# Attention by halves of a query tile: 64 queries against 192 keys, four quarters of the array, denominators per group

## The chip, the cores and the metric

The kernel runs on one core of a Trainium2 chip. The core has a matrix engine (TensorE, PE in the profile; its weight loads are shown apart as PEld), VectorE (DVE), ScalarE (ACT), GpSimd (POOL) and SyncE (SP), which here only issues transfers. Every engine works through its own list of instructions in order; they wait for each other by semaphores. The metric is the device time of one execution in microseconds; lower is better.

## What is computed

Three layers in a row, in float32: sliding-window attention with a linear bias by distance (4 batches, 8 heads, 576 positions, head size 64, window 128), a dense layer pair (512 to 2048 to 512) with a clipped square between, and a routed layer that is skipped per token. The change touches the attention and, by the order of its rows, `w_in` of the dense layer.

```python
def _attn_ref(q, k, v):
    B, H, S, D = q.shape
    window = 128
    scores = 1.0 / np.sqrt(D) * np.matmul(q, k.transpose(0, 1, 3, 2))
    rel = np.arange(S)[:, None] - np.arange(S)[None, :]
    slopes = 2.0 ** (-8.0 * (np.arange(H, dtype=np.float32) + 1) / H)
    bias = slopes[:, None, None] * (-np.abs(rel).astype(np.float32))[None, :, :]
    mask = (rel >= 0) & (rel < window)
    scores = np.where(mask, scores + bias[None], -1000000000.0)
    scores = scores - np.max(scores, axis=-1, keepdims=True)
    attn = np.exp(scores)
    attn = attn / (np.sum(attn, axis=-1, keepdims=True) + 1e-09)
    return np.matmul(attn, v).astype(np.float32)
```

## The kernel before

The 4 x 576 positions are 2304 rows, cut into 18 tiles `t` of 128 queries. A window of 128 makes a query tile meet the 256 keys of its own tile and the one before it. A tile is done in two groups `g` of four heads (`g = 2t`, `2t + 1`), so there are 36 groups. A batch ends in the middle of a tile (576 is 4.5 tiles), so with a period of nine tiles some are special: `t % 9 == 0` needs 128 keys only, `t % 9 == 5` needs 192, `t % 9 == 4` has a bias table of its own.

One group goes through these steps:

- `scores(g)` on PE (L956): four heads, each 128 queries against up to 256 keys with 64 rows of the array; two heads that lie in different row halves of the array can run side by side. The results go to two PSUM banks, and groups take turns between two pairs of banks.
- `shift(g, n)` on DVE (L651): adds the bias and gives the negative row maximum `nmax`, a custom instruction and a read of its accumulator per head.
- `exps(g, n)` on ACT (L493): the exponential in place, with the row sum by an accumulator that a second instruction reads.
- `denominators(t)` on DVE (L661, L662): two small instructions that give `rden` for the eight heads of a tile, so it runs at every second group, ahead of the next group's `shift`. It waits for the last exponential of the tile.
- `scale` on POOL (L391): multiplies the four heads by `rden`.
- `turn(g)` on PE (L969): eight transposes of 128 x 128. `turned_out(g)` copies the result from PSUM to `probsT`, half on ACT (L502) and half on DVE (L670).
- `mix(g)` on PE (L986): probabilities times values, eight products that fill 64 columns of the array each, two side by side. `mixed_out(g)` on DVE (L676) copies the result to `xt_all`.

The order is written by hand as a pipeline over `i`: in step `i` each engine does its part of group `i`, and the later parts of older groups (`T_BACK = 3` groups back for `turn` and `turned_out`, `PV_BACK = 4` for `mix` and `mixed_out`). On DVE a step is: `denominators` of the tile that ended one group before, the four `shift`, `turned_out`, `mixed_out`. On PE it is `scores(i)`, `turn(i - 3)`, `mix(i - 4)`. On ACT it is the first exponential, `turned_out`, three exponentials.

From step 26 on, ACT and DVE also prepare weights for the dense layer between the groups: `w_upper` (ACT L484) and `w_lower` (DVE L633) after steps 26, 28, 30 and 32, and `split_upper` (ACT L518) and `split_lower` (DVE L696) after steps 31 and 33. When the last group is mixed, two more `w_lower` follow, and then the dense layer, whose first own instruction on DVE is the clip at L783. SP issues all loads in one fixed order: bias, pieces of `q` and `k`, values tile by tile (each waits until an older values buffer is free), and between them the dense layer's weights.

In source a PE instruction of 32-bit data is one line, but the trace shows two matmuls and two weight loads for it (transposes: one each). A record of 128 x 256 `x8` is thus four source instructions.

Of the kernel before, what the change touches and what calls it, by code (L numbers as in the profile page):

```python
# [5 lines left out]
F32 = mybir.dt.float32  # L6
# [3 lines left out]
ALU = mybir.AluOpType  # L10
# [20 lines left out]
T_BACK, PV_BACK = 3, 4  # L31
ORDER = (0, 2, 1, 3)
PZ = 4
VR = 4
SEAM = S // P
# [10 lines left out]
ROUTE_STEPS = 12  # L46
LAG = 2


def constants():  # L50
# [8 lines left out]
    base = np.empty((P, 2, 2 * P), np.float32)  # L59
    for kind, t in enumerate((1, SEAM)):  # L60
        q = P * t + np.arange(P)[:, None]
        k = P * (t - 1) + np.arange(2 * P)[None, :]
        seen = (q >= k) & (q - k < WIN) & (k >= q // S * S)
        base[:, kind] = np.where(seen, -4.0 * (q - k), MASKED)
# [10 lines left out]
def keys_from(t):  # L75

    if t % PERIOD == 0:
        return P
    return P // 2 if t % PERIOD == SEAM + 1 else 0


def blocks(t):

    return (1,) if t % PERIOD == 0 else (0, 1)
# [14 lines left out]
def build(nc, q_d, k_d, v_d, w_in, w_out, w_gs, w1, w2, cst_d, base_d, over_d, tok_d, out):  # L99
# [4 lines left out]
    with ctx:  # L104
# [17 lines left out]
        for i in range(4):  # L122
# [10 lines left out]
        xt_h, _, _ = at("xt_h", [P, KD, CT], F32R)  # L133
        xt_l, _, _ = at("xt_l", [P, KD, CT], F32R)
# [13 lines left out]
        sums, _, _ = at("sums", [P, 2, H], F32)  # L148
        rsum, _, _ = at("rsum", [P, 2, H], F32)
        rden, _, _ = at("rden", [P, 2, H], F32)  # L150
# [17 lines left out]
        bias, _, place = at("bias", [P, 2, H, 2 * P], F32, place)  # L168
        probsT, _, place = at("probsT", [P, 2, PAIRS, 4 * P], F32, place)
        assert place <= A_W + 16 * CHUNK  # L170
        v_sb, _, place = at("v_sb", [P, VR, DM], F32, A_G)
        probs, _, place = at("probs", [P, PZ, HG, 2 * P], F32, place)
        assert place <= A_G_END

# [48 lines left out]
            q_in0 q_in1 q_in2 q_in3 q_in4 q_in5 q_in6 k_in0 k_in1 k_in2 k_in3 k_in4 k_in5 k_in6 v_in0 v_in1 v_in2 v_in3 base_in bias_done  # L223
            scores_done shifted exp_done den_step scaled edge_cleared pt_done pt_act pt_dve pv_done xt_copied
# [29 lines left out]
        def columns(t):  # L254

            return slice(keys_from(t), 2 * P)
# [11 lines left out]
        def _(sp):  # L268
# [26 lines left out]
            sp.dma_start(bias[:, :, 0, :], base_d).then_inc(s["base_in"], 16)  # L295
# [898 lines left out]
```

## Time and profile before

| | |
|---|---|
| median of 3 runs | 569.74 us (568.22 to 569.96) |
| the profiled execution's own time | 569.57 us |
| its span in the trace | 567.9 us |
| busy: PE, PEld, DVE, ACT, POOL | 95%, 84%, 46%, 40%, 33% of the span |
| attention | from 6.9 us (first scores) to 134 us (last `mixed_out`) |
| dense and routed layer | from 135.4 us (first clip) to the end |

The busy shares are means over the whole span. The change concerns the first quarter of it, where the shares are quite different, so the stretches before 135 us are read by themselves: which engine the others wait for there, and how long one group takes from one `scores` (or one first exponential) to the next.

### The profile page before, as it was taken

The numbers are of one execution on the slowest core, as the hardware profiler recorded it, in microseconds if no ns is written. First come the engines' busy times: TensorE is split into PE (matmuls) and PEld (weight loads), VectorE is DVE, ScalarE is ACT, GpSimd is POOL, SyncE is SP. The second block draws the span as 40 slices with busy tenths as digits, with TensorE's granted clock in tenths as the row PEclk, the third lists the DMA queues.
The fourth block names the chain that finished last, engine by engine and source line by source line (L and its number), as shares of the span: only waits on it lengthen the run. The fifth ranks groups of instructions, "written<-read, shape, count | busy, mean of one in ns | idle before, by whom it ended". The sixth has DMA issues, their size and how long they took to land.

```text
span 567.9 us, 9728 instructions
## 1 busy us (share of the span) xinstructions
PE 539.1 (95%) x3390; PEld 475.1 (84%) x3390; DVE 262.9 (46%) x776; ACT 227.2 (40%) x585; POOL 185.8 (33%) x273
## 2 busy tenths in 40 slices
PE   4999998787999999999999999999999999999994
PEld 3677776576989899898998989989899898998984
DVE  3888787756772333423334233342333423334223
ACT  4888887755652332223322233222332223322221
POOL 5565464451432222242222322223222232222320
PEclk9999999989999999999999999999999999999997
DMA  8698211104300010200102001020010200102001
GB/s 247 218 382 317 46 55 39 37 3 175 121 1 1 1 57 2 57 0 1 55 0 56 0 0 55 0 56 0 0 55 0 56 0 0 55 2 57 1 1 58
DMA packets 19222, 32.18 MB, mean 57 GB/s; under 512 B 2017, under 2 KB 6498, under 8 KB 19186
## 3 DMA queue, kind: packets, MB, share of 16 engines
q1 hardware_dynamic: 18674, 31.65, 17.0%
q8 instruction: 19, 0.31, 0.2%
q0 software_dynamic: 512, 0.08, 0.1%
q14 instruction: 17, 0.14, 0.1%
HBM read 22.98 MB, written 8.74 MB: 56 GB/s over the span
## 4 chain that ended last, share of the span: by engine, by line
PE 87%; ACT 6%; issue 3%; DVE 2%; POOL 1%; DMA 1%; SPq 0%; DVEq 0%; ACTq 0%
PE bank L937 12%; PE bank L1025 12%; PE bank L939 12%; PE bank L938 12%; PE bank L1026 12%; PE bank L1027 12%; PE bank L969 4%; ACT probs L493 4%; PE bank L986 4%; PE bank L956 3%; PE bank L1046 3%; PE bank L1039 1%; POOL probs L391 1%; DMA k_sb<-in_k 1%; ACT probsT L502 1%
## 5 line engine op out<-in xcount | busy, mean ns | idle before, releaser
L401 POOL TENSOR_TENSOR g_l<-g_tmp,g_h 128x384 fp32r<-128x384 f32 x96 | 101.2, 1054 | 300.5 <-ACT g_h L549 284.5
L783 DVE TENSOR_SCALAR g_tmp<-bank 128x384 f32<-128x384 f32 x96 | 53.4, 557 | 191.4 <-PE bank L939 191.4
L542 ACT ACTIVATE g_tmp<-g_tmp 128x384 f32<-128x384 f32 x96 | 50.4, 525 | 224.7 <-DVE g_tmp L783 224.5
L937 PE MATMUL bank<-xt_h,win_h 128*128 128x384 f32 x384 | 130.0, 338 | 3.5 <-DVE g_tmp L788 3.5
L939 PE MATMUL bank<-xt_h,win_l 128*128 128x384 f32 x384 | 129.5, 337 | 0.0
L938 PE MATMUL bank<-xt_l,win_h 128*128 128x384 f32 x384 | 129.0, 336 | 0.0
L1025 PE MATMUL bank<-wout_h,g_h 128*128 128x512 f32 x288 | 114.0, 396 | 0.0
L1027 PE MATMUL bank<-wout_h,g_l 128*128 128x512 f32 x288 | 113.4, 394 | 0.0
L1026 PE MATMUL bank<-wout_l,g_h 128*128 128x512 f32 x288 | 113.2, 393 | 0.0
L391 POOL TENSOR_SCALAR probs<-probs,rden 128x256 f32<-128x256 f32 (+2 forms) x144 | 63.4, 465 | 53.6 <-DVE rden L662 53.6
L493 ACT ACTIVATE probs<-probs,nmax 128x256 f32<-128x256 f32 (+2 forms) x144 | 68.9, 481 | 30.0 <-DVE nmax L651 29.0
L937 PEld LDWEIGHTS bank<-xt_h,win_h 128*128 128x128 f32 x384 | 72.1, 188 | 7.6 <-issue 4.0
L788 DVE TENSOR_TENSOR g_tmp<-bank,g_tmp 128x384 f32<-128x384 f32 x96 | 53.6, 558 | 52.5 <-ACT g_tmp L542 52.5
L938 PEld LDWEIGHTS bank<-xt_l,win_h 128*128 128x128 f32 x384 | 72.1, 188 | 3.5
L549 ACT ACTIVATE g_h<-g_tmp 128x384 fp32r<-128x384 f32 x96 | 50.4, 525 | 56.8 <-DVE g_tmp L788 56.1
L939 PEld LDWEIGHTS bank<-xt_h,win_l 128*128 128x128 f32 x384 | 72.0, 188 | 0.0
L1027 PEld LDWEIGHTS bank<-wout_h,g_l 128*128 128x128 f32 x288 | 54.0, 188 | 11.6
L1025 PEld LDWEIGHTS bank<-wout_h,g_h 128*128 128x128 f32 x288 | 54.2, 188 | 9.1 <-POOL g_l L401 0.4
L1026 PEld LDWEIGHTS bank<-wout_l,g_h 128*128 128x128 f32 x288 | 54.1, 188 | 9.0
L651 DVE CUSTOM_DVE_ANT_0 probs<-bank,bias 128x256 f32<-128x256 f32 (+2 forms) x144 | 49.8, 398 | 10.2 <-PE bank L956 10.0
L956 PE MATMUL bank<-k_sb,q_sb 64*128 64x256 f32 (+2 forms) x288 | 41.0, 410 | 7.8 <-DMA k_sb<-in_k 7.8
L969 PE MATMUL bank<-cst,probs 128*128 128x128 f32 x272 | 38.8, 286 | 9.9 <-POOL probs L391 7.1
(66 smaller groups left out, 425.8 us busy)
## 6 DMA issues: line engine op xcount, KB each, us to landing
v_sb<-in_v SPq DMA_DIRECT2D x18, 256.0 KB, 2.9
out<-x_rows_sb SPq DMA_DIRECT2D x6, 768.0 KB, 3.5
win_raw<-in_w_in SPq DMA_DIRECT2D x4, 1024.0 KB, 10.7
wout_raw<-in_w_out SPq DMA_DIRECT2D x4, 1024.0 KB, 7.3
x_rows<-x_rows_sb SPq DMA_DIRECT2D x5, 769.5 KB, 5.8
q_sb<-in_q SPq DMA_DIRECT2D x1, 1536.0 KB, 10.5
k_sb<-in_k SPq DMA_DIRECT2D x1, 1536.0 KB, 13.8
q_sb<-in_q SPq DMA_DIRECT2D x1, 1280.0 KB, 6.7
```

Of the source, the lines that this page charges most:

```text
L391: nc.gpsimd.tensor_scalar(p, p, rden[:, t % 2, h:h + 1], 1.0, ALU.mult, ALU.mult).then_inc(s["scaled"], 1)
L401: nc.gpsimd.tensor_tensor(g_l[:, f % 4, :], g_tmp[:, f % 2, :], g_h[:, f % 4, :].bitcast(F32), ALU.subtract).then_inc(s["g_lo"], 1)
L493: nc.scalar.activation(p, p, ACT.Exp, bias=nmax[:, g % PZ, h:h + 1], scale=-1.0, accum_out=sums[:, t % 2, i:i + 1]).then_inc(s["exp_done"], 1)
L788: nc.vector.tensor_tensor(g_tmp[:, f % 2, :], HB[f % 2][:, 0:CT], g_tmp[:, f % 2, :], ALU.max).then_inc(s["g_done"], 1)
L937: pe.matmul(dst, ah, bh, start=(i == 0), stop=False)
L938: pe.matmul(dst, ah, bl, start=False, stop=False)
L939: last = pe.matmul(dst, al, bh, start=False, stop=end)
L956: pe.matmul(SCORES[g % 2][h % 2][:, o + cols.start:o + 2 * P], q_sb[row, pair, P * t:P * t + P], k_sb[row, pair, start:P * (t + 1)], start ...
L969: end = pe.transpose(TURN[pair][:, P * n:P * n + P], probs[:, g % PZ, h, P * b:P * b + P], ident)
L1025: pe.matmul(ACC[j][:, :], gh, wout_h[f // 4][:, f % 4, :], start=(f == 0), stop=False)
L1026: pe.matmul(ACC[j][:, :], gh, wout_l[f // 4][:, f % 4, :], start=False, stop=False)
L1027: last = pe.matmul(ACC[j][:, :], gl, wout_h[f // 4][:, f % 4, :], start=False, stop=(f == NF - 1))
```

## The change

A query tile is worked on as two halves of 64 queries. A half meets 192 keys only (its own 64 and the 128 before), so every group is 192 wide, in all tiles; the special tiles are now told apart by four kinds of bias table.

- `scores`: every head is done in two halves, and the two row halves (heads) and two column halves (queries) of the array are four quarters of 64 x 64. Heads of the second row half have their keys rolled by 64, so they take two instructions (128 and 64 keys). A group has 12 products instead of 4.
- `turn`: six transposes instead of eight; the 64 columns that are left of two heads share one. `turned_out` on DVE copies 256 columns instead of 512; on ACT it stays at 512.
- `mix`: eight products with 128 rows, 64 columns and 64 queries each, then eight with 64 rows, spread over the four quarters. Both PSUM banks are used by each group, so `mix(g)` waits for `mixed_out(g - 1)` instead of `g - 2`. `mixed_out` is two copies of 128 x 128, one step later (`MIX_BACK = 5`) and now the first thing in a DVE step.
- `denominators(g)` runs after every group, on four heads, before the next group's `shift`.
- `scale` on POOL has 192 columns in all groups; the zeroing of a margin (L387) is gone. The bias tables of later kinds are made by POOL between the first groups (`slopes`).
- Values are loaded a second time, shifted by 64 rows (`shifted_v`, 19 loads of 256 KB), and the bias base is 768 KB in three loads instead of 256 KB in one.
- The rows of `w_in` are reordered on the host to fit the new order of heads in `xt_all`.

```diff
-T_BACK, PV_BACK = 3, 4
+T_BACK, PV_BACK, MIX_BACK = 3, 4, 5
...
             def load_values(t):
-                after(sp, s["pv_done"], 2 * (t - VR + 2))
-                sp.dma_start(v_sb[:, t % VR, :], v_d[P * t:P * t + P, :]).then_inc(s[f"v_in{t % VR}"], 16)
+                after(sp, s["pv_done"], QUADS * 2 * (t - VR + 2))
+                sp.dma_start(v_sb[:, t % VR, :], v_d[P * t + HQ:P * t + HQ + P, :]).then_inc(s[f"v_in{t % VR}"], 16)
+            def load_shifted(u):
+                after(sp, s["pv_done"], QUADS * 2 * (u - VR + 1))
+                sp.dma_start(shifted_v[:, u % VR, :], v_d[P * u:P * u + P, :]).then_inc(s[f"u_in{u % VR}"], 16)
...
-            for t in range(NT):
-                scale(t)
+            def slopes(t):
+                for h in range(2, H):
+                    nc.gpsimd.tensor_scalar(bias(t, h), bias(t, h % 2), 2.0 ** (h % 2 - h), 1.0, ALU.mult, ALU.mult).then_inc(s["bias_done"], 1)
+            def scale(g):
+                pool.wait_ge(s["den_step"], 2 * g + 2)
+                for h in range(HG):
+                    p = probs[:, g % PZ, h, :]
+                    nc.gpsimd.tensor_scalar(p, p, rden[:, g % PZ, h:h + 1], 1.0, ALU.mult, ALU.mult).then_inc(s["scaled"], 1)
+            pool.wait_ge(s["base_first"], 16)
+            slopes(0)
+            pool.wait_ge(s["base_rest"], 32)
+            slopes(1)
+            for g in range(NG):
+                scale(g)
+                if g in BIAS_AFTER:
+                    slopes(BIAS_AFTER[g])
...
-            def denominators(t):
-                dve.wait_ge(s["exp_done"], H * (t + 1))
-                after(dve, s["scaled"], H * (t - 1))
+            def denominators(g):
+                z = g % PZ
+                dve.wait_ge(s["exp_done"], HG * (g + 1))
+                after(dve, s["scaled"], HG * (g - PZ + 1))
...
             def mixed_out(g):
                 t, half = g // 2, g % 2
-                dve.wait_ge(s["pv_done"], g + 1)
-                nc.vector.tensor_copy(xt_all[:, PAIRS * half:PAIRS * half + PAIRS, P * t:P * t + P],
-                                      MIXED[g % 2][:, 0:PAIRS * P].rearrange("p (a n) -> p a n", a=PAIRS)).then_inc(s["xt_copied"], 1)
+                dve.wait_ge(s["pv_done"], QUADS * (g + 1))
+                for m in range(2):
+                    nc.vector.tensor_copy(xt_all[:, PAIRS * half + m, P * t:P * t + P], MIXED[m][:, 0:P]).then_inc(s["xt_copied"], 1)
...
-                g, turned, mixed = stage(i, 0), stage(i, T_BACK), stage(i, PV_BACK)
-                done = stage(i, 1)
-                if done is not None and done % 2 == 1:
-                    denominators(done // 2)
+                g, done, turned, mixed = (stage(i, lag) for lag in (0, 1, T_BACK, MIX_BACK))
+                if mixed is not None:
+                    mixed_out(mixed)
+                if done is not None:
+                    denominators(done)
...
-                if mixed is not None:
-                    mixed_out(mixed)
...
                 after(pe, s["shifted"], HG * (g - 1))
+                for m in range(PAIRS):
+                    for qh in range(2):
+                        for r in range(2):
+                            row, q0, k0 = slice(D * r, D * r + D), P * t + HQ * qh, P * (t - 1) + HQ * qh
+                            dst, pair = SCORES[g % 2][r][HQ * qh:HQ * qh + HQ, KW * m:KW * m + KW], PAIRS * half + m
+                            parts = ((0, HQ), (HQ, HQ), (P, HQ)) if t == 0 else ((0, P), (P, HQ)) if r else ((0, KW),)
+                            for o, n in parts:
+                                at_ = (o + HQ * r) % KW
+                                end = pe.matmul(dst[:, at_:at_ + n], q_sb[row, pair, q0:q0 + HQ], k_sb[row, pair, max(k0 + o, 0):max(k0 + o, 0) + n],
+                                                start=True, stop=True)
...
             def mix(g):
...
+                after(pe, s["xt_copied"], 2 * g)
...
+                for qh in range(2):
+                    v_all = shifted_v[:, t % VR, :] if qh else v_sb[:, max(t - 1, 0) % VR, :]
+                    for h in (0, 2, 1, 3):
+                        o = P * h + HQ * qh
+                        pe.matmul(mixed(h, qh), of(v_all, h), probsT[:, z, o:o + HQ], start=(qh == 0), stop=False)
                 pe.wait_ge(s["pt_dve"], g + 1)
-                after(pe, s["xt_copied"], g - 1)
...
+                for qh in range(2):
+                    for h in range(HG):
+                        r, o = h % 2, HG * P + P * (h // 2) + HQ * qh
+                        row = slice(HQ * r, HQ * r + HQ)
+                        v_all = v_sb[row, t % VR, :] if r == qh else shifted_v[row, (t + qh) % VR, :]
+                        end = pe.matmul(mixed(h, qh), of(v_all, h), probsT[row, z, o:o + HQ], start=False, stop=(qh == 1))
+                        if qh == 1:
+                            end.then_inc(s["pv_done"], 1)
```

How this moves instructions is seen best in the built programs. On DVE, between the steps of two groups in the middle of the attention, before (L651 is `shift` with the read of its accumulator, L661 and L662 the denominators of a tile, L670 `turned_out`, L676 `mixed_out`):

```order
L661 TENSOR_SCALAR rsum<-sums 128x8
L662 RECIPROCAL rden<-rsum 128x8
L651 ISA probs,nmax<-bank,bias 128x256
L651 ISA nmax 128x1
...
L670 COPY probsT<-bank 128x512
L676 COPY xt_all<-bank 128x2x128
L651 ISA probs,nmax<-bank,bias 128x256
L651 ISA nmax 128x1
```

and after (L672 is `shift`, L682 and L683 the denominators of a group, L690 `turned_out`, L697 `mixed_out`):

```order
L697 COPY xt_all<-bank 128x128 x2
L682 TENSOR_SCALAR rsum<-sums 128x4
L683 RECIPROCAL rden<-rsum 128x4
L672 ISA probs,nmax<-bank,bias_late 128x192
L672 ISA nmax 128x1
...
L690 COPY probsT<-bank 128x256
L697 COPY xt_all<-bank 128x128 x2
L682 TENSOR_SCALAR rsum<-sums 128x4
```

The two denominator instructions, which stood ahead of every second group of `shift`, stand ahead of each, and the copies of the mixed result stand right before them.

On PE, one step in the middle of the attention, before (L956 scores, L969 transposes, L986 mix):

```order
L956 MATMUL bank<-k_sb,q_sb 128x256 x4
L969 MATMUL bank<-cst,probs 128x128 x8
L986 MATMUL bank<-probsT,v_sb 64x128 x8
L956 MATMUL bank<-k_sb,q_sb 128x192 x4
L969 MATMUL bank<-cst,probs 128x128 x8
```

and after (L978 scores, L988 and L994 transposes, L1019 and L1026 the two halves of mix):

```order
L978 MATMUL bank<-k_sb,q_sb 64x192
L978 MATMUL bank<-k_sb,q_sb 64x128
L978 MATMUL bank<-k_sb,q_sb 64x64
...
L988 MATMUL bank<-cst,probs 128x128 x4
L994 MATMUL bank<-cst,probs 128x128 x2
L1019 MATMUL bank<-probsT,v_sb 64x64 x4
L1019 MATMUL bank<-probsT,shifted_v 64x64 x4
L1026 MATMUL bank<-probsT,v_sb 64x64
L1026 MATMUL bank<-probsT,shifted_v 64x64
...
```

The step keeps its order, but has 34 products of smaller size instead of 20; the three rows of scores stand four times each.

## Rows read from the trace of the kernel before

**Rows 1.** Windows: stretch, length, busy us (instructions) by engine, clock, DMA share, GB/s
```profile
20.00:56.00 36.00, 36.00 (x375) 27.76 (x372) 30.38 (x132) 29.85 (x109) 22.06 (x51) 1.00 0.87 313
...
118.00:120.00 2.00, 1.37 (x7) 1.37 (x8) 2.00 (x11) 2.00 (x9) 2.00 (x6) 0.60 0.02 4
```

**Rows 2.** Chain that ended last, 30 to 35 us: start, length, engine, tile, line
```profile
30.48 1.06 PE bank L956 x8
31.55 1.02 PE bank L969 x8
32.57 1.02 PE bank L986 x16
33.60 0.85 PE bank L956 x8
```

**Rows 3.** ScalarE by time: the first exponential of groups 0, 5, 26 and 35
```profile
8.67 0.40 ACT L493 ACTIVATE probs<-probs,nmax 128x128 f32<-128x128 f32 x1 [6.49 <-DVE nmax L651]
...
20.19 0.51 ACT L493 ACTIVATE probs<-probs,nmax 128x256 f32<-128x256 f32 x1
...
83.55 0.51 ACT L493 ACTIVATE probs<-probs,nmax 128x256 f32<-128x256 f32 x1 [0.90 <-DVE nmax L651]
...
119.55 0.50 ACT L493 ACTIVATE probs<-probs,nmax 128x256 f32<-128x256 f32 x1
```

**Rows 4.** ScalarE by time, a group of 192 keys: start, length, [idle before]
```profile
35.61 0.46 ACT L493 ACTIVATE probs<-probs,nmax 128x192 f32<-128x192 f32 x1 [0.83 <-DVE nmax L651]
...
36.07 0.58 ACT L502 ACTIVATE probsT<-bank 128x512 f32<-128x512 f32 x1
36.55 0.44 ACT L493 ACTIVATE probs<-probs,nmax 128x192 f32<-128x192 f32 x1
...
37.42 0.44 ACT L493 ACTIVATE probs<-probs,nmax 128x192 f32<-128x192 f32 x1
...
39.77 0.44 ACT L493 ACTIVATE probs<-probs,nmax 128x192 f32<-128x192 f32 x1
```

**Rows 5.** VectorE by time, the same groups
```profile
35.02 0.20 DVE L662 RECIPROCAL rden<-rsum 128x8 f32<-128x8 f32 x1
35.21 0.36 DVE L651 CUSTOM_DVE_ANT_0 probs<-bank,bias 128x192 f32<-128x192 f32 x1
...
36.33 0.69 DVE L670 COPY probsT<-bank 128x512 f32<-128x512 f32 x1
36.93 0.41 DVE L676 COPY xt_all<-bank 128x256 f32<-128x256 f32 x1
...
40.33 0.17 DVE L661 TENSOR_SCALAR rsum<-sums 128x8 f32<-128x8 f32 x1 [0.47 <-ACT probs L493]
40.54 0.20 DVE L662 RECIPROCAL rden<-rsum 128x8 f32<-128x8 f32 x1
40.73 0.42 DVE L651 CUSTOM_DVE_ANT_0 probs<-bank,bias 128x256 f32<-128x256 f32 x1
```

**Rows 6.** TensorE by time: nine products of eight columns, the first and the last
```profile
235.26 0.18 PE L1058 MATMUL bank<-oneh,upper 128*128 128x8 bf16 x1
...
235.43 0.22 PE L1056 MATMUL bank<-oneh,ones 128*128 128x8 bf16 x3
```

**Rows 7.** ScalarE by time: the first exponential of groups 27, 31 and 32
```profile
87.76 0.51 ACT L493 ACTIVATE probs<-probs,nmax 128x256 f32<-128x256 f32 x1 [1.14 <-DVE nmax L651]
...
102.78 0.51 ACT L493 ACTIVATE probs<-probs,nmax 128x256 f32<-128x256 f32 x1 [1.10 <-DVE nmax L651]
...
107.83 0.51 ACT L493 ACTIVATE probs<-probs,nmax 128x256 f32<-128x256 f32 x1 [1.76 <-DVE nmax L651]
```

**Rows 8.** VectorE by time: weight work after groups 26 and 31
```profile
86.66 0.73 DVE L633 TENSOR_TENSOR win_l<-win_raw,win_h 128x512 fp32r<-128x512 f32 x1 [1.18 <-ACT win_h L484]
...
106.10 0.96 DVE L696 TENSOR_TENSOR xt_l<-xt_all,xt_h 128x768 fp32r<-128x768 f32 x1 [1.39 <-ACT xt_h L518]
```

**Rows 9.** Chain that ended last: the dense layer's first clip
```profile
135.36 0.48 DVE g_tmp L783
```

More of the change, by code:

```diff
@@ L46 @@
 ROUTE_STEPS = 12
+KINDS = 4
 LAG = 2
@@ L685, in attention @@
                 if g is not None:
-                    for n in range(HG):
-                        shift(g, n)
+                    for h in range(HG):
+                        shift(g, h)
                 if turned is not None:
                     turned_out(turned)
-                if mixed is not None:
-                    mixed_out(mixed)
             def split_lower(c, half):
@@ L807, in dense @@
                     split_lower(c + 1, 1)
-            for i in range(NG + PV_BACK):
+            for i in range(NG + MIX_BACK):
                 if i == 1:
@@ L950, in scores @@
                 after(pe, s["shifted"], HG * (g - 1))
-                cols = columns(t)
-                start = P * (t - 1) + cols.start
-                for h in range(HG):
-                    row, pair = slice(D * (h % 2), D * (h % 2) + D), PAIRS * half + h // 2
-                    o = 2 * P * (h // 2)
-                    pe.matmul(SCORES[g % 2][h % 2][:, o + cols.start:o + 2 * P], q_sb[row, pair, P * t:P * t + P],
-                              k_sb[row, pair, start:P * (t + 1)], start=True, stop=True).then_inc(s["scores_done"], 1)
@@ new lines, in turn @@
+            def turn(g):
+                pe.wait_ge(s["scaled"], HG * (g + 1))
+                after(pe, s["pt_act"], g)
+                for h in range(HG):
+                    end = pe.transpose(TURN[0][:, P * h:P * h + P], probs[:, g % PZ, h, HQ * (h % 2):HQ * (h % 2) + P], ident)
+                end.then_inc(s["pt_done"], 1)
+                after(pe, s["pt_dve"], g)
+                flat = probs[:, g % PZ, :, :].rearrange("p h k -> p (h k)")
+                for m in range(PAIRS):
+                    o = 2 * KW * m + P
+                    end = pe.transpose(TURN[1][:, P * m:P * m + P], flat[:, o:o + P], ident)
+                end.then_inc(s["pt_done"], 1)
@@ L972, in mix @@
             def mix(g):
-                t, half = g // 2, g % 2
+                t, half, z = g // 2, g % 2, g % 2
                 pe.wait_ge(s[f"v_in{t % VR}"], 16 * (t // VR + 1))
+                for u in (t, t + 1):
+                    pe.wait_ge(s[f"u_in{u % VR}"], 16 * (u // VR + 1))
                 pe.wait_ge(s["pt_act"], g + 1)
-                pe.wait_ge(s["pt_dve"], g + 1)
-                after(pe, s["xt_copied"], g - 1)
-                seen = blocks(t)
-                for pair in range(PAIRS):
-                    for n, b in enumerate(seen):
-                        for side in range(2):
-                            h = HG * half + 2 * pair + side
-                            o = P * (len(seen) * side + n)
-                            end = pe.matmul(MIXED[g % 2][D * side:D * side + D, P * pair:P * pair + P], v_sb[:, (t - 1 + b) % VR, D * h:D * h + D],
-                                            probsT[:, g % 2, pair, o:o + P], start=(n == 0), stop=(n == len(seen) - 1))
@@ L1175 @@
     cst, base, over, tok = constants()
-    vt = np.ascontiguousarray(v.transpose(0, 2, 1, 3).reshape(N, DM))
+    vt = np.zeros((N + P, DM), np.float32)
+    vt[HQ:HQ + N] = v.transpose(0, 2, 1, 3).reshape(N, DM)
+    mixed = np.array([HG * half + h for half in range(2) for h in (0, 2, 3, 1)])
+    w_rows = (D * mixed[:, None] + np.arange(D)[None, :]).ravel()
     arrays = {
```

170 lines of the change are left out of this document (83 added, 87 removed).

## The prediction, made before the changed kernel ran

> **What bounds the kernel now.** The page comes first: TensorE is busy for most of the span, but that is a mean over the dense layers too. The change touches only what lies before the dense layers, so I read the windows there. Between 20 and 56 us TensorE is busy for all 36 us, VectorE for 30.4, ScalarE for 29.9, GpSimd for 22.1, at full clock [rows 1]. TensorE is the bound there, but with only a sixth to spare on two other engines. The chain of waits gives its price for a group: 1.06 us of scores, 1.02 of transposes, 1.02 of mix, together 3.1 us [rows 2]. From the first exponential of group 5 to that of group 26 (20.19 and 83.55 us) it takes 63.36 us for 21 groups, 3.02 each [rows 3].
>
> The second thing to see is a round trip between ScalarE and VectorE. At a tile's end VectorE waits for the last exponential (idle 0.47 us, released by ACT), computes the denominators, and only then shifts the next group, for whose first exponential ScalarE has waited 0.83 us [rows 4, 5]. Now this happens at every second group. In between, a group follows with no such wait, so the two engines catch up and TensorE stays the bound.
>
> **The sum is made** against the profiled execution's own 569.57 us (span 567.9 us); the median of the runs is 569.74 us, 0.17 more, which I neglect.
>
> **Part 1: what TensorE saves.** Scores: a row half streams two heads of 192 keys in today's narrow tiles, which costs 0.85 us for the group [rows 2]. In the changed kernel a quarter streams the same two times 192 columns, so 0.85 us if the four quarters run side by side. From 1.06 and 0.85 the 64 columns that differ cost 0.21, so 192 columns stream for about 0.64 and 0.21 is start and changeover. If only two quarters run at a time it is 2 x 0.64 + 0.21 = 1.49. Transposes: eight take 1.02, six about 0.80 (about 0.11 each, the rest fixed). Mix: 16 records of 128 columns, two side by side, take 1.02, of which about 0.87 streams. The first half of the new mix has 16 records of 64 columns two by two: 0.44; the second half 16 records four by four: 0.22 (two by two 0.44); with about 0.15 for each start this is 0.96 to 1.18. Products of eight columns follow each other 0.028 us apart (the first of nine starts at 235.26, the seventh at 235.43) [rows 6]; the new mix has 32 records, so if none can start closer than that it is 0.90, with a start 1.05 to 1.2. TensorE per group: 0.85 + 0.80 + 1.1 = 2.75 us; lower bound 2.61, upper bound 1.49 + 0.80 + 1.2 = 3.49.
>
> **Part 2: what the denominators per group cost.** VectorE's list puts them ahead of each group's shift, and everything queued behind them on VectorE (the four shifts, then the copy of the transposes) waits for the last exponential of the group before; ScalarE then waits for the first shift. So the round trip that stands at every second group now stands at each. Its length comes from the tile that already is 192 wide. ScalarE: first exponential 35.61, fourth 37.42: 1.81 us, with the 0.48 of `turned_out` inside (36.07 to 36.55) [rows 4]. Fourth exponential to the sum on VectorE: 39.77 to 40.33 = 0.56 [rows 4, 5]. Sum to reciprocal 0.21, reciprocal to shift 0.19, shift to first exponential 35.21 to 35.61 = 0.40 [rows 4, 5]. Together 1.81 + 0.56 + 0.21 + 0.19 + 0.40 = **3.17 us per group**. Four columns instead of eight in the two small instructions change that by under 0.02.
>
> Is something else late inside it? VectorE's other work in a round: four shifts to 36.33 (1.12 us after the first), a copy of 256 columns (about 0.33), two copies of 128 columns (0.40 to 0.55, from the 0.41 that one copy of 256 takes) [rows 5]. That is 2.0 of the 2.78 us until the sum can start, so `mixed_out`, which the change puts ahead of the denominators, is covered with 0.8 us to spare. GpSimd was busy 22.1 us for the 11.6 groups of 36 us, 1.9 each with mostly 256 columns [rows 1], which is 1.3 less than a round. TensorE: 2.75 of 3.17. So 3.17 is what I take for a round; TensorE's saving of 0.35 us per group ends in idle time. `mix(g)` now waits for the copy of `g - 1`: that copy starts about 1.5 us after a round's first shift and the next mix is due only about 2.4 us after it, so this wait is covered too.
>
> **Part 3: the sum by stretches.** Start, groups 0 to 5: now 8.67 to 20.19 = 11.52 us [rows 3], fast because the first tile is 128 wide and five groups have little behind them. Changed: three rounds without `turned_out`, 3.17 - 0.48 = 2.69 each, and two of 3.17: 14.41, so **+2.9**. The smaller first bias load (192 instead of 256 KB) could bring the first group forward by some 0.2; left out.
> Middle, 21 rounds: 66.57 against 63.36: **+3.2**.
> Weights, groups 26 to 35: now 83.55 to 119.55 = 36.0 us [rows 3]. After group 26 the chain is: fourth exponential, ScalarE's weight split, VectorE's (which waited 1.18 us for it), shift: 4.21 us to the next group (83.55 to 87.76) [rows 3, 7, 8]. Today `mixed_out` runs during that wait and no denominators follow. In the changed list the copies (0.40) and the denominators (0.40) come behind the weight work. Narrower exponentials give back 4 x 0.05, the shift 0.06 [rows 3 to 5]. So 4.21 + 0.80 - 0.26 = 4.75, four times. With the split of the activations (102.78 to 107.83, 5.05 us [rows 7], 0.96 of it VectorE's [rows 8]) denominators are there already, so only the copies come on top: 5.05 + 0.40 - 0.26 = 5.19, twice. Three plain rounds: 9.51. Sum 38.9: **+2.9**.
> End: from the first exponential of group 35 to the clip it is 15.8 us now (119.55 to 135.36) [rows 3, 9]. The last group but one has its denominators a round earlier, so GpSimd has four instead of eight multiplications there (about -1.8 if last); against it the last mix waits for the copy of the one before (about +0.6), and the mix may be a little longer. TensorE's half clock (granted 0.60 at 118 to 120 us [rows 1]) falls into this stretch now and may again. I take 0, between -1.8 and +1.5.
> Sum: 2.9 + 3.2 + 2.9 = +9.0; less 29 x 0.02 for the smaller denominators, about +8.5. The dense layers keep their instructions. Forecast 569.57 + 8.5 = **578.1 us**.
>
> **Part 4: transfers.** The second copy of the values adds 19 x 256 KB and the bias 512 KB, 5.5 MB, to a stretch in which 313 GB/s already flow [rows 1]; that is some 17 us more of full queues. The place to look is the load of the shifted values that the mix of group 10 needs. In the fixed order 15.9 MB stand up to and with it: 51 us at 313 GB/s, 44 us at a full share (313 / 0.87 = 360 GB/s), and some 2 us for the first transfer. Group 14's first exponential comes at 8.67 + 14.4 + 9 x 3.17 = 51.6 us, the mix of group 10 is due about 1 us before it and can start 1.8 us late before a round gets longer. So the load comes at 46 to 53 us for a limit near 52: 0 to 2.5 us with the waits of SP between; a gain is excluded, since transfers are only added. I take 0.
>
> **Rivals.**
> *TensorE stays the bound, because the quarters do not all run at once* (the change does not do what it says). At the upper bound of 3.49 us it is 0.32 above the round: 24 plain rounds and a part of the start, about +8 us on top, 586 us; half of that if three quarters overlap. For it: the program gives each product in two passes, and a quarter's next piece may hold up the next quarter. Against it: two heads in row halves and two in column halves do run side by side now, 16 records of mix in the time of eight transposes [rows 2].
> The Trainium skill, "TensorE: Matmul & The Clock Gate", section "Part 3: Packing small matmuls", states that matmuls start and end strictly in program order, and that a weight load overlaps a running matmul only where the row group differs. By that rule quarters that differ only in columns would not overlap, and the group would come to the 3.49 above or more. The mix of now, whose pairs differ only in columns, speaks against the strict form of it.
> *Values late*: tile 5's shifted values and those after it, as in part 4, with the full 2.5 us or somewhat more: 581 us.
> *Clock*: TensorE idles about 2 us per weight round, as it did before the fall to 0.60; at half clock its 2.75 us become 5.5 against rounds of 4.75. Up to six rounds of 0.5 to 0.8: 582 us.
> *Faster*: the round trip is shorter than read, because ScalarE and VectorE overlap across groups after all, and TensorE's 2.75 us is the round. Then 29 rounds at -0.42 give -12: 566 us. It decides at 3.17 - 8.5 / 29 = 2.88 us. Against it: every second group of now shows the full trip, and the list leaves no way around it.
>
> **How the numbers follow.** A measurement of this kernel tells 0.3%, 1.7 us, from no change. Chances: forecast 0.61, TensorE bound 0.19, values late 0.06, clock 0.05, faster 0.06, no change 0.03. So faster 0.06, same 0.03, slower 0.91. The forecast alone spans 575 to 581 (a round of 3.12 to 3.22, 29 times, is 1.5 each way; the end 1.5). The range leaves out the faster case and the far end of TensorE's: 574 to 587.
>
> **What would show it.** In the changed trace: first exponentials 3.1 to 3.2 us apart in all plain groups, even and odd alike; VectorE idle before each sum, released by ACT; TensorE with idle time between 20 and 80 us where it has none now; scores at 0.85 us. It is wrong if the distance between groups is TensorE's own sum of scores, transposes and mix without a gap (over 3.3), or under 2.9, or if mix waits for values.

## The result and the profile after

The changed kernel takes 581.43 us (median of 4 runs, 580.94 to 582.43) against 569.76 us before in the same comparison: a ratio of 1.0213, 95% interval 1.0189 to 1.0237, or +11.7 us. The profiled execution took 580.97 us with a span of 579.3 us; the one before took 569.57 us with a span of 567.9 us, so the two spans differ by 11.4 us. The forecast was 578.1 us, in a range from 574 to 587.

First the windows of the changed kernel, as in [rows 1] (stretch, length, busy us and instructions of TensorE, weight load, VectorE, ScalarE and GpSimd, granted clock, DMA share, GB/s):

```profile
20.00:56.00 36.00, 28.37 (x649) 24.38 (x644) 26.05 (x148) 25.97 (x100) 20.31 (x52) 1.00 0.93 335
...
145.00:152.00 7.00, 6.24 (x18) 5.78 (x19) 5.40 (x10) 5.93 (x13) 2.73 (x2) 0.51 1.04 394
```

TensorE, busy without a gap between 20 and 56 us before [rows 1], now stands still for 7.6 of those 36 us, and no other engine is full. The last line is where dense work begins: TensorE runs at half clock (0.51, the 1.2 GHz level).

ScalarE by time in the changed kernel, the first exponential of groups 0, 4, 5, two in the middle (19 and 20), 26, 27 and 35 (start, length, idle time before and its releaser), to be held against [rows 3, 4, 7]:

```profile
8.65 0.46 ACT L518 ACTIVATE probs<-probs,nmax 128x192 f32<-128x192 f32 x1 [6.48 <-DVE nmax L672]
...
20.51 0.46 ACT L518 ACTIVATE probs<-probs,nmax 128x192 f32<-128x192 f32 x1 [1.44 <-DVE nmax L672]
23.68 0.46 ACT L518 ACTIVATE probs<-probs,nmax 128x192 f32<-128x192 f32 x1 [0.83 <-DVE nmax L672]
...
68.48 0.46 ACT L518 ACTIVATE probs<-probs,nmax 128x192 f32<-128x192 f32 x1 [0.83 <-DVE nmax L672]
...
71.66 0.45 ACT L518 ACTIVATE probs<-probs,nmax 128x192 f32<-128x192 f32 x1 [0.83 <-DVE nmax L672]
...
90.73 0.45 ACT L518 ACTIVATE probs<-probs,nmax 128x192 f32<-128x192 f32 x1 [0.83 <-DVE nmax L672]
95.42 0.46 ACT L518 ACTIVATE probs<-probs,nmax 128x192 f32<-128x192 f32 x1 [1.83 <-DVE nmax L672]
...
129.33 0.46 ACT L518 ACTIVATE probs<-probs,nmax 128x192 f32<-128x192 f32 x1 [0.83 <-DVE nmax L672]
```

The 0.83 us that ScalarE waited at every second group before [rows 4] stands at every group now, and a round (the distance from one group's first exponential to the next) is 3.17 us: 68.48, 71.66. VectorE's side of one such round:

```profile
70.86 0.17 DVE L682 TENSOR_SCALAR rsum<-sums 128x4 f32<-128x4 f32 x1 [0.85 <-ACT probs L518]
71.06 0.18 DVE L683 RECIPROCAL rden<-rsum 128x4 f32<-128x4 f32 x1
71.25 0.36 DVE L672 CUSTOM_DVE_ANT_0 probs<-bank,bias_late 128x192 f32<-128x192 f32 x1
...
72.71 0.48 DVE L697 COPY xt_all<-bank 128x128 f32<-128x128 f32 x2
74.03 0.17 DVE L682 TENSOR_SCALAR rsum<-sums 128x4 f32<-128x4 f32 x1 [0.84 <-ACT probs L518]
```

The steps are those of [rows 5]: sum, reciprocal 0.20 later, shift 0.19 later, and the next sum waits for ScalarE. Both engines idle in turn, 0.83 and 0.85 us in each round.

| stretch, by first exponentials | before | changed | forecast of the difference | measured |
|---|---|---|---|---|
| groups 0 to 5 | 11.52 | 15.03 | +2.9 | +3.5 |
| groups 5 to 26 | 63.36 | 67.05 | +3.2 | +3.7 |
| groups 26 to 35 | 36.00 | 38.60 | +2.9 | +2.6 |
| group 35 to the first clip | 15.73 | 14.53 | 0 | -1.2 |
| smaller denominators, 29 x 0.02 | | | -0.5 | not seen |
| start to the first clip | 135.28 | 143.86 | +8.5 | +8.6 |
| first clip to the end of the span | 432.6 | 435.4 | 0 | +2.8 |

The two first clips on VectorE, before and after (start, length):

```profile
135.28 0.55 DVE L783 TENSOR_SCALAR g_tmp<-bank 128x384 f32<-128x384 f32 x1
```

```profile
143.86 0.55 DVE L802 TENSOR_SCALAR g_tmp<-bank 128x384 f32<-128x384 f32 x1
```

(The 135.36 of [rows 9] is where the chain of waits enters the clip; here both kernels are read by the start of the instruction.) Up to the clip the change costs almost what was forecast, 8.6 us for 8.5. That the two agree so closely is in part luck: the stretches were off by +0.6, +0.5, -0.3 and -1.2 us, and the 0.5 us taken off for the denominators did not show. The 2.8 us that were missing come behind the clip.

### The profile page after: what moved, and what is told of

It reads as the page before. It is cut to its first block, busy times and chain, and to the rows that moved or that the text cites. A ratio compares the mean times of both kernels' runs of the same rounds, so it can differ in the third digit from the quotient of the medians.

```text
span 579.3 us, 12222 instructions
## 1 busy us (share of the span) xinstructions
PE 530.9 (92%) x4566; PEld 478.8 (83%) x4566; DVE 255.8 (44%) x848; ACT 223.6 (39%) x585; POOL 183.6 (32%) x286
## 4 chain that ended last, share of the span: by engine, by line
PE 75%; ACT 5%; issue 3%; DVE 2%; DVEq 0%; ACTq 0%
PE bank L956 12%; PE bank L1065 12%; PE bank L958 12%; PE bank L957 12%; PE bank L1066 12%; PE bank L1067 12%; ACT probs L518 3%; PE bank L1086 3%; PE bank L1079 1%; ACT probsT L526 1%; DVE xt_all L697 1%; PE bank L1019 0%; ACT win_h L510 0%; PE bank L1026 0%; PE bank L988 0%
## 5 line engine op out<-in xcount | busy, mean ns | idle before, releaser
L956 PE MATMUL bank<-xt_h,win_h 128*128 128x384 f32 x384 | 130.8, 341 | 3.7 <-DVE g_tmp L807 3.7
L518 ACT ACTIVATE probs<-probs,nmax 128x192 f32<-128x192 f32 x144 | 63.9, 446 | 43.1 <-DVE nmax L672 42.2
L956 PEld LDWEIGHTS bank<-xt_h,win_h 128*128 128x128 f32 x384 | 72.7, 189 | 7.5 <-issue 3.8
L411 POOL TENSOR_SCALAR probs<-probs,rden 128x192 f32<-128x192 f32 x144 | 58.5, 425 | 59.7 <-DVE rden L683 59.4
L1067 PEld LDWEIGHTS bank<-wout_h,g_l 128*128 128x128 f32 x288 | 54.3, 188 | 11.7
L978 PE MATMUL bank<-k_sb,q_sb 64*64 64x128 f32 (+2 forms) x912 | 37.8, 283 | 11.8 <-DMA k_sb<-in_k 7.6
L978 PEld LDWEIGHTS bank<-k_sb,q_sb 64*64 64x64 f32 x912 | 34.1, 142 | 12.8 <-DMA q_sb<-in_q 7.1
L672 DVE CUSTOM_DVE_ANT_0 probs<-bank,bias_late 128x192 f32<-128x192 f32 x112 | 33.5, 354 | 1.5 <-issue 0.7
```

The costliest lines, as they stand in the source:

```text
L411: nc.gpsimd.tensor_scalar(p, p, rden[:, g % PZ, h:h + 1], 1.0, ALU.mult, ALU.mult).then_inc(s["scaled"], 1)
L518: nc.scalar.activation(p, p, ACT.Exp, bias=nmax[:, g % PZ, h:h + 1], scale=-1.0, accum_out=sums[:, g % PZ, h:h + 1]).then_inc(s["exp_done" ...
L956: pe.matmul(dst, ah, bh, start=(i == 0), stop=False)
L978: end = pe.matmul(dst[:, at_:at_ + n], q_sb[row, pair, q0:q0 + HQ], k_sb[row, pair, max(k0 + o, 0):max(k0 + o, 0) + n], start=True, stop=True)
L1067: last = pe.matmul(ACC[j][:, :], gl, wout_h[f // 4][:, f % 4, :], start=False, stop=(f == NF - 1))
```

## The experiments

In each comparison the kernel before ran on the same chip; its medians were 570.5 to 570.8 us.

**Is it the place of the denominators?** On the changed kernel, in VectorE's step:

```diff
                 if mixed is not None:
                     mixed_out(mixed)
-                if done is not None:
-                    denominators(done)
                 if g is not None:
                     for h in range(HG):
                         shift(g, h)
+                if done is not None:
+                    denominators(done)
```

> The changed kernel, with the denominators of a group moved behind the next group's four shifts on VectorE; nothing else. Theory (the round trip exponential - sum - shift bounds a round at 3.17 us): the trip leaves the path, the next bound is TensorE's 0.85 + 0.80 + 0.90 = 2.55 us, so 21 middle rounds save up to 13 us, six weight rounds 0.4 us each, some more in plain rounds there: 563 to 568 us. If the transfers of values cannot follow so fast, up to 8 us of that stay: 571. Rival (TensorE bounds the changed kernel, its quarters not side by side): rounds stay at 3.17 and the time within 1 us of 581.4.

570.27 us (566.87 to 572.39), ratio to before 0.999 (0.9964 to 1.0016): 11 us came back, by this one move. That is not the 563 to 568 us expected, but close to the 571 allowed for late values. The chain of waits of this version, around 50 us, is TensorE alone (start, length, engine, tile, line; scores, transposes, mix):

```profile
49.82 0.73 PE bank L978 x13
50.55 0.59 PE bank L988 x4
51.14 0.22 PE bank L994 x2
51.36 0.61 PE bank L1019 x16
51.97 0.39 PE bank L1026 x16
```

That is 2.54 us for a group: 0.73 scores, 0.81 transposes, 1.00 mix, where before it was 1.06 (0.85 in a narrow tile), 1.02 and 1.02 [rows 2]. So the saving on TensorE is real, and larger than forecast. Yet the time only came back to that of before. In the profiled execution (572.39 us, the slowest of the ten) three things took the saving: rounds 4 and 5, 5.36 and 4.17 us, where the scores of group 4 start at 17.50 us, 0.1 us after a piece of the keys landed; a dense start 2.3 us longer than that of the kernel before, which the fourth experiment explains; and, most of all, one stretch on the way. ScalarE, the first exponentials of groups 10 and 11:

```profile
36.74 0.46 ACT L518 ACTIVATE probs<-probs,nmax 128x192 f32<-128x192 f32 x1 [0.27 <-DVE nmax L672]
...
45.20 0.46 ACT L518 ACTIVATE probs<-probs,nmax 128x192 f32<-128x192 f32 x1 [6.12 <-DVE nmax L672]
```

TensorE before that, and the window (columns as above):

```profile
41.40 0.70 PE L1019 MATMUL bank<-probsT,v_sb 128*64 128x64 f32 x8 [4.54 <-issue]
```

```profile
37.00:42.00 5.00, 0.60 (x12) 0.63 (x13) 1.13 (x7) 2.08 (x9) 1.62 (x4) 0.78 1.06 388
```

One round takes 8.46 us: the mix of group 6 stood for 4.54 us. It began 0.2 us after the shifted values of block 4 landed, which it needs (41.20 us, issued at 28.62), and the DMA engines were full (388 GB/s). The same load was late in the changed kernel too:

```profile
39.96 0.45 PE L1019 MATMUL bank<-probsT,v_sb 128*64 128x64 f32 x8 [1.22 <-issue]
```

It landed at 39.76 us there and the mix of group 6 started 0.2 us later, but the round took only 3.24 us. Slower rounds had hidden a wait that quicker rounds meet.

**Do the denominators alone cost it, without any of the other changes?** On the kernel before: denominators and scaling per group of four heads instead of per tile of eight (`sums`, `rsum`, `rden` by group, `scale(g)` with its own wait), ahead of the shifts and then behind them:

```diff
-                if done is not None and done % 2 == 1:
-                    denominators(done // 2)
+                if done is not None:
+                    denominators(done)
```

> The kernel before, with denominators and scaling per group instead of per tile, ahead of the next group's shift as in the change; the matrix work untouched. Theory: a 256-wide round becomes 1.97 + 0.62 + 0.21 + 0.19 + 0.46 = 3.45 us, every one; middle 70.8 against 63.4 us, start 2 to 3 more, so 578 to 582 us, about as slow as the changed kernel. Rival (the loss comes from the quarters, the second values or the clock): within 2 us of 569.8.

> The same as e2, but the denominators behind the next group's four shifts. Theory: the trip is off the path, TensorE's 3.1 us per group bounds, middle about as now (63 to 65 us), weight rounds 0.4 us shorter where denominators stood ahead of the shift: 564 to 570 us, 12 us or more below e2. Rival: the same as e2, since the extra instructions cost and not their place.

Ahead: 582.13 us (581.36 to 583.43), ratio 1.0205 (1.0156 to 1.0253). Behind: 565.46 us (564.56 to 566.14), ratio 0.9908 (0.988 to 0.9935). ScalarE in the first of the two, then the chain of waits in the second:

```profile
56.94 0.51 ACT L493 ACTIVATE probs<-probs,nmax 128x256 f32<-128x256 f32 x1 [0.89 <-DVE nmax L651]
60.39 0.51 ACT L493 ACTIVATE probs<-probs,nmax 128x256 f32<-128x256 f32 x1 [0.89 <-DVE nmax L651]
```

```profile
39.60 1.02 PE bank L970 x8
40.62 1.02 PE bank L987 x16
41.65 1.06 PE bank L957 x8
```

With 256 keys the round trip is 3.45 us (four longer exponentials), with TensorE idle; behind the shifts TensorE's 3.11 us are the round. The first alone loses as much as the whole change, with none of its other parts; that the two sums agree is chance, as its rounds are longer (3.45 against 3.17 us) and its other stretches shorter. The two differ in the place of the denominators alone, so the place is what costs. The second is 5.2 us faster than the kernel before, but differs from it in two things, the place and the scaling by group instead of by tile; no run separates them. The gain does not come evenly: from group 0 to group 21 it is 0.8 us, from there to group 26 another 1.1, and 2.7 us in groups 26 to 35. Between 20 and 56 us TensorE is without a gap in both, with 375 [rows 1] and 374 products.

**Is the round really that chain?** On the changed kernel, one step of it left out:

```diff
-                link("den_step", 2 * g + 1, nc.vector.tensor_scalar(rsum[:, z, :], sums[:, z, :], 1e-9, None, ALU.add))
-                nc.vector.reciprocal(rden[:, z, :], rsum[:, z, :]).then_inc(s["den_step"], 1)
+                nc.vector.reciprocal(rden[:, z, :], sums[:, z, :]).then_inc(s["den_step"], 2)
```

> The changed kernel without the small add ahead of the reciprocal (the sums go into the reciprocal as they are; 1e-9 is left out of the denominators). Theory (every round is the round trip from the last exponential over the denominators to the first exponential): one step of 0.21 us goes from each of 35 rounds, plain rounds of 2.96 us, 581.4 - 7.4 = 574 us. Rival (TensorE with its products of quarters sets the round): rounds stay at 3.17 us, 581 us.

576.22 us (574.96 to 580.14), ratio 1.0123 (1.0079 to 1.0167). The rounds went to 3.05 us, not 2.96. ScalarE, then VectorE:

```profile
67.24 0.46 ACT L518 ACTIVATE probs<-probs,nmax 128x192 f32<-128x192 f32 x1 [0.70 <-DVE nmax L672]
...
70.29 0.46 ACT L518 ACTIVATE probs<-probs,nmax 128x192 f32<-128x192 f32 x1 [0.71 <-DVE nmax L672]
```

```profile
72.73 0.18 DVE L682 RECIPROCAL rden<-sums 128x4 f32<-128x4 f32 x1 [0.91 <-issue]
72.94 0.36 DVE L672 CUSTOM_DVE_ANT_0 probs<-bank,bias_late 128x192 f32<-128x192 f32 x1
```

A step taken out of the chain shortens every plain round, so it is the chain. Of the 0.21 us that the step took, 0.12 came back: the reciprocal now begins 0.64 us behind the start of the last exponential, where the sum began 0.57 us behind it, and the shift follows it after 0.21 instead of 0.19 us. The trip to the clip is 4.4 us shorter (139.42 against 143.86).

**Are the second copies of the values to blame for the rounds over 3.17?** The changed kernel without 15 of the 19 loads:

```diff
-            load_shifted(4)
...
-                pe.wait_ge(s[f"u_in{u % VR}"], 16 * (u // VR + 1))
+                pe.wait_ge(s[f"u_in{u % VR}"], 16)
```

> The changed kernel without its second copies of the values from the fourth block on (15 loads of 256 KB); the products of the later groups read the first four blocks again, so part of the mixing is done with old values. Theory (the transfers cost nothing but the 0.6 us of the start and the 0.5 us of the middle by which the rounds ran over 3.17 us each): rounds of 3.17 us without the longer ones of 3.23 to 3.36 us, 580.3 us. Rival (the longer rounds come from elsewhere): the same long rounds, 581.4 us.

579.83 us in one run, which by itself can't be told from 581.4. The trace decides (ScalarE, first exponentials of groups 4, 8 and 9):

```profile
20.68 0.46 ACT L511 ACTIVATE probs<-probs,nmax 128x192 f32<-128x192 f32 x1 [1.44 <-DVE nmax L665]
...
33.35 0.45 ACT L511 ACTIVATE probs<-probs,nmax 128x192 f32<-128x192 f32 x1 [0.83 <-DVE nmax L665]
36.58 0.46 ACT L511 ACTIVATE probs<-probs,nmax 128x192 f32<-128x192 f32 x1 [0.90 <-DVE nmax L665]
```

The long rounds are still there: 1.44 us of idle time before group 4 as in the changed kernel, 3.23 us from group 8 to 9 (33.35 to 36.58), and groups 5 to 26 take 67.13 us against 67.05. The theory that these loads lengthen the rounds falls. It does not clear transfers as such: from 44 to 48 us the DMA engines were as full without these loads (a share of 1.01) as with them (1.03).

**Is the rest the clock at the dense start?** The changed kernel, with work without use on TensorE:

```diff
+            for _ in range(14):
+                pe.matmul(ACC[0][:, :], win_h[0][:, 0, 0:P], win_h[0][:, 1, :], start=True, stop=True)
             pe.wait_ge(s["xt_copied"], 2 * NG)
```

> The changed kernel, with 14 products of 512 columns on TensorE behind the last mix, whose results nobody reads, so that it does not idle before the dense layer. Theory (2.9 us of the loss are the half clock at 145 to 152 us): the clock stays full there, the first dense step takes 4.2 instead of 7.0 us, 578.5 us. Rival (the first dense steps wait for something else): 581.4 us or more.

579.27 us (578.75 to 581.96), ratio 1.0164 (1.0113 to 1.0215). The third and fourth step of the dense layer on TensorE, in the kernel before and in the changed one:

```profile
137.18 0.41 PE L937 MATMUL bank<-xt_h,win_h 128*128 128x384 f32 x1 [3.48 <-DVE g_tmp L788]
...
141.44 0.33 PE L937 MATMUL bank<-xt_h,win_h 128*128 128x384 f32 x1
```

```profile
145.76 0.66 PE L956 MATMUL bank<-xt_h,win_h 128*128 128x384 f32 x1 [3.65 <-DVE g_tmp L807]
...
152.83 0.33 PE L956 MATMUL bank<-xt_h,win_h 128*128 128x384 f32 x1
```

4.26 us before, 7.07 us in the changed kernel, with single products of 0.52 instead of 0.33 us. With the products without use the clock is full there and the step is 4.26 us again:

```profile
146.00:154.00 8.00, 7.76 (x41) 6.95 (x40) 7.01 (x13) 7.22 (x15) 4.08 (x3) 1.00 1.05 390
```

So the 2.8 us behind the clip are the clock. It is the traces that show this: the whole gained 2.2 us, as this run's first clip came 0.7 us later, at 144.56, and the intervals of the two ratios (1.0189 to 1.0237 and 1.0113 to 1.0215) overlap. The price is not the same in every version: the same step took 5.69 us with fewer values, 5.81 without the add, 6.25 and 6.30 in the two versions with late denominators and no products, and 5.82 and 5.80 in the two versions of the kernel before. TensorE's idle time ahead of it does not tell a slow start from a quick one: 3.48 us before the full-clock start of the kernel before, and 3.48 us before the slow start of its version with late denominators. Why the kernel before keeps its clock stays open.

**Can the late values of the first experiment be mended, and what bounds it then?** Late denominators, with the loads of block 4 and after put ahead of the large pieces of queries, keys and weights; then also with the 14 products:

> The changed kernel with the denominators behind the four shifts, and the loads in another order: the values of block 4 and after ahead of the large pieces of queries, keys and weights. Theory (in the version with late denominators alone the 8.46 us round at group 11 waits for values that landed at 41.2 us, 12.6 us after their issue, behind 4 MB of other loads, and the half clock that follows lengthens rounds 12 and 15): that stall goes, rounds of 2.54 us throughout from group 6, 570.3 - 7 = 563.5 us (562 to 565). Rival (the stall is a shortage of transfer time as such, whatever the order): it moves to another group, 568 to 571 us.

> As the run before, with 14 products of 512 columns without use behind the last mix on TensorE, ahead of its wait for the mixed rows. Theory (the dense layers begin at half the clock, which costs 2.0 us between the third and the fourth step of them: 6.25 us against 4.26): 2 us less than without the products, 561.5 us if those give 563.5. Rival (the dense start is slow for another reason): as without them, or 1 us more.

567.97 us (565.03 to 571.25), ratio 0.9957 (0.9926 to 0.9988), and 564.66 us (562.15 to 568.07), ratio 0.9904 (0.9871 to 0.9936). The 8.46 us round went (in the first of the two group 11 comes at 36.33 instead of 45.20 us), but neither came to the 561.5 to 563.5 us expected: other long rounds came, with TensorE breaking off in the midst of its scores. Two pieces of one `scores` in the version with products:

```profile
72.03 0.58 PE L984 MATMUL bank<-k_sb,q_sb 64*64 64x192 f32 x12
73.73 0.57 PE L984 MATMUL bank<-k_sb,q_sb 64*64 64x192 f32 x12 [1.12 <-issue]
```

Nothing that the profile names holds TensorE there. To see whether full DMA engines have to do with it, three of the four weight blocks were loaded among the last values (the cut is against the changed kernel):

```diff
-            load_weights(0, "out")
...
-            load_weights(1, "in")
...
-            load_weights(1, "out")
...
+                if t > NT - 4:
+                    load_weights(*SPLITS[t - NT + 4])
```

> The version with late denominators, values first and the products without use, with three of the four weight blocks of 1 MB loaded behind the last values (from about 90 us) instead of between 40 and 65 us. Theory (TensorE's breaks of 0.8 to 1.2 us in the midst of its scores at groups 15, 19, 21 and 23 come from instructions that arrive late while the DMA engines are full): the breaks between 55 and 80 us go, 564.7 - 4 = 560.5 us. Rival (they come with the number of instructions alone, 256 to a packet, whatever else is loaded): as many breaks as before, 564.5 us.

565.12 us (563.28 to 567.37), ratio 0.9905 (0.9869 to 0.9941): no gain. The windows of 60 to 85 us, without and with the move:

```profile
60.00:85.00 25.00, 21.94 (x514) 19.18 (x515) 17.48 (x104) 19.62 (x77) 13.86 (x36) 1.00 0.70 227
```

```profile
60.00:85.00 25.00, 22.49 (x542) 19.57 (x542) 18.79 (x110) 20.83 (x80) 14.62 (x36) 1.00 0.34 113
```

Where the DMA share fell, the rounds at groups 21 and 23 went from 3.63 and 3.96 to 2.54 us each and more products were done in the same time; at groups 15, 17 and 19, where the engines were still busy (shares of 0.91 to 0.98 between 44 and 62 us), they stayed long (3.43, 3.75, 4.53 us). So the breaks go with busy DMA engines (half of the theory). In the profiled executions groups 5 to 26 took 57.98 instead of 59.62 us, but rounds 4 and 5 took 4.76 and 4.36 instead of 4.69 and 3.68 us; over all runs no gain is left.

The rival had its share too. In all eight versions of the changed kernel the breaks of over 0.5 us inside scores, from group 9 on, lie at the same few places of TensorE's list. One of them, in the changed kernel and in the version with fewer values:

```profile
46.18 0.56 PE L978 MATMUL bank<-k_sb,q_sb 64*64 64x192 f32 x9
48.01 0.71 PE L978 MATMUL bank<-k_sb,q_sb 64*64 64x128 f32 x15 [1.27 <-issue]
```

```profile
45.84 0.56 PE L971 MATMUL bank<-k_sb,q_sb 64*64 64x192 f32 x9
47.86 0.72 PE L971 MATMUL bank<-k_sb,q_sb 64*64 64x128 f32 x15 [1.46 <-issue]
```

The places come after 468, 717, 842, 966, 1091, 1215 and 1340 of the trace's products. Counted with weight loads and semaphore instructions they are 255 to 257 of TensorE's records apart (512 for the first distance). Each such break ended 1.2 to 1.7 us after a packet of 16 KB on the page's instruction queue had come in; where that packet was in more than 1.8 us ahead, no place broke. The Trainium skill, "Runtime: NRT & Kernel Launch", section "Instruction fetch mechanics", states that an engine's instructions are refilled in blocks of 256 and that crossing a block's end is mostly hidden. The distances and the packets agree with the block; hidden it was not at these places, where breaks of 0.6 to 3.1 us stand. So instructions that arrive late while the DMA engines are busy fit all of this; the profile does not say which engine a packet is for, so it stays an inference. The changed kernel has more of them to fetch: 28 such packets (0.46 MB) against 19.

**The best version.** The kernel before with late denominators per group, and the 14 products:

> The kernel before with denominators of each group behind its shifts, and with 14 products of 512 columns without use behind the last mix on TensorE. Theory (its dense layers too begin at half the clock: 5.80 us from the third to the fourth step against 4.19 to 4.26 where the clock is full): 1.5 us less than the version without the products, 565.5 - 1.5 = 564 us. Rival (the kernel before has its short stretch of half clock anyway and it only moves): 565.5 us or more.

563.29 us (563.07 to 563.8), ratio 0.9871 (0.9842 to 0.99): 7.5 us faster than the kernel before and, across comparisons, about 18 us faster than the changed one. The windows of the dense start, first without and then with the products:

```profile
131.00:139.00 8.00, 7.90 (x33) 7.38 (x34) 5.87 (x10) 6.66 (x13) 4.17 (x3) 0.79 1.05 390
```

```profile
131.00:139.00 8.00, 8.00 (x41) 7.30 (x42) 7.02 (x12) 7.31 (x15) 4.20 (x3) 1.00 1.05 393
```

## Why the prediction was right, and where its sum was not

- **The round trip (part 2)** was right in mechanism and size. Forecast 3.17 us per round, measured 3.17 in nearly all plain rounds; the move of the denominators behind the shifts takes it away, and the kernel before gets the same kind of loss from the denominators alone. The 0.02 us per round taken off for the smaller instructions did not show.
- **The wait at every second group** before was rated as covered, since the engines catch up in between. Where TensorE has no gap it was: up to group 21 the version with late denominators per group is 0.8 us ahead. Behind that it was not all covered: that version takes 33.3 instead of 36.0 us for groups 26 to 35. How much of this is the wait, and how much the scaling by tile, no run tells; the one long gap of TensorE that the trace names between 63 and 83 us before, 0.55 us at 73.45, waits for GpSimd's scaling.
- **TensorE per group (part 1)** was sized too long: 2.54 us against 2.75, and below the lower bound of 2.61 (scores 0.73 against 0.85, transposes 0.81 against 0.80, mix 1.00 against 1.1). It did not touch the time, because the round trip was longer, as forecast. The rival that the quarters don't run together is refuted. The four quarters in the changed kernel's mix start within 0.02 us of each other and run side by side:

```profile
43.35 0.27 PE L1026 MATMUL bank<-probsT,v_sb 64*64 64x64 f32 x1
43.36 0.27 PE L1026 MATMUL bank<-probsT,shifted_v 64*64 64x64 f32 x1
43.37 0.27 PE L1026 MATMUL bank<-probsT,v_sb 64*64 64x64 f32 x1
43.37 0.27 PE L1026 MATMUL bank<-probsT,shifted_v 64*64 64x64 f32 x1
```

  By the rule of the Trainium skill weighed in the prediction ("TensorE: Matmul & The Clock Gate", "Part 3: Packing small matmuls") a group would have come to 3.49 us or more; the measured 2.54 us decide against the prediction's reading of it, in which quarters that differ only in columns could not overlap. The same section has a measured speedup of 2.38 for three column tiles, which speaks against that reading as well.
- **The start** was 0.6 us too short: one round, that of group 4, took 3.78 instead of 3.17 us, with ScalarE's wait at 1.44 instead of 0.83 us. It is the same without the later value loads (1.44). The time lies on VectorE: the sum took 0.34 instead of 0.17 us and the shift came 0.63 instead of 0.19 us behind the reciprocal, with nothing that the profile names:

```profile
20.11 0.36 DVE L672 CUSTOM_DVE_ANT_0 probs<-bank,bias_late 128x192 f32<-128x192 f32 x1 [0.45 <-issue]
```

  Its cause stays open.
- **The middle** was 0.5 us too short, in a few rounds of 3.22 to 3.36 us. In two of them, at groups 9 and 13, TensorE breaks off in the midst of its scores for 1.15 and 1.27 us, at the places named above. The round trip hides most of it, not all.
- **The weights** were 0.3 us too long: 4.69 and 5.17 us (4.75 and 5.19 forecast).
- **The end** was rated 0 and came out at -1.2 us, within its bounds (-1.8 to +1.5).
- **The dense layers** are the term that the sum lacked. "The dense layers keep their instructions" was taken as no cost; they keep them, but begin at half clock, +2.8 us, which the fourth experiment gives back. The rival on the clock looked for it in the weight rounds, where idle time hides it: the changed kernel's two stretches of half clock there (104 to 108 and 120 to 126 us) cost nothing that the rounds show. With this term the forecast would have been 581 us.
- **Transfers (part 4)** were rightly rated 0 at rounds of 3.17 us, with little to spare. The load that the prediction looked at, block 6 of the shifted values for the mix of group 10, landed at 52.90 us, at the late end of the 46 to 53 forecast, and that mix started at 53.11, TensorE idle for 1.03 us. So mix did wait for values, which the prediction had named as a sign of being wrong; the round behind it took 3.28 us. At rounds of 2.54 us the load of block 4, for the mix of group 6, cost 4.5 us at once.

## What to carry to other kernels

Where two engines hand work to each other, read which of them waits at each round, and put a step that waits for the other engine's last result behind the work on which that engine waits; one reordered step was worth 11 us here. A saving on the engine that bounds a stretch pays only up to the next-longest chain, so price that chain first, and then the transfers that a quicker round would meet. Where TensorE stands idle ahead of a dense stretch, read its granted clock there before and after the change: a slow start cost 1.4 to 2.8 us here, behind idle times that looked alike.

## What the runs showed of the hardware

- Products on the four 64 x 64 quarters of TensorE, issued one after the other, start within 0.02 us and last 0.27 us each at full clock, side by side.
- 14 products without use ahead of the dense start kept its clock full and shortened the stretch behind the first clip by 2.9 us in the changed kernel, 1.4 in the best version and 2.1 in the version with values first (profiled executions); by the medians 2.2, 2.2 and 3.3 us.
- With the DMA engines busy, TensorE broke off for 0.6 to 3.1 us at fixed places of its instruction list, 255 to 257 records apart, and went on 1.2 to 1.7 us after a 16 KB packet of the instruction queue had come in.
- Taking a small VectorE instruction of 0.21 us out of a chain gave back 0.12 us; the next one then began 0.07 us later behind the last exponential.
